# Two attention units scored in one TensorE visit, and a reordered prelude, in a pooled-attention plus two-FFN kernel

### What is the reference?

```python
k_p = k.reshape(B, H, Sp, pool, D).mean(axis=3)      # pool = 8, Sp = 72
v_p = v.reshape(B, H, Sp, pool, D).mean(axis=3)
scores = scale * np.matmul(q, k_p.transpose(0, 1, 3, 2))
scores = scores - np.max(scores, axis=-1, keepdims=True)
attn = np.exp(scores)
attn = attn / (np.sum(attn, axis=-1, keepdims=True) + 1e-09)
x = np.matmul(attn, v_p)                             # then laid out as tokens x 512
h = x @ w_in1;  y = (h - np.tanh(h)) @ w_out1
h = y @ w_in2;  out = (h * np.cos(h)) @ w_out2
```

### What was edited?

In tiles 0 to 6 the scores of the fifth unit are computed in chunk 9, right behind those of the fourth and after a wait for these, into PSUM columns behind them. Their probabilities go to an SBUF buffer of their own, and the `small` tile of maxima and sums grows by one slot. VectorE takes both maxima in chunk 9; ScalarE takes the fourth unit's exponentials in chunk 9 when both maxima are ready, and the fifth's in chunk 10, behind the activations of chunk 12. TensorE's turn of the fourth unit, in chunk 10, overwrites the shared banks and waits for the fifth's exponentials.

In `hidden` the order of the three products goes outside the loop over blocks, with x_lo last. In `output` of chunk 0 each bank takes its three products in a row, and g_lo is waited for ahead of the first. In the prelude the small loads of values (`load_rest`) are issued from ScalarE's queue at the start, GpSimd adds these up first, the units use other buffers, the values product of unit 0 stands ahead of the turn of unit 2, and there are other numbers of filler transposes (`keep_busy`).

```diff
+        probs_5th = sb("probs_5th", [P, PAIRS * SP])
-        FIRST_SET = [0, 1, 2, 3, 0]
+        FIRST_SET = [3, 1, 2, 0, 4]
+        FIFTH = 5
-        BETWEEN = (24, 14, 5)
+        BETWEEN = (24, 14, 8)
+        AFTER = (7, 6)
+        def fifth_at(j):
+            return j // 2 * 512 + (PAIRS + j % 2) * SP
...
             # hidden
-                for k in range(KB):
-                    if isinstance(t, int) and t == 0 and c == 0:
-                        pe.wait_ge(x_split, KB)
-                    elif c == 0:
-                        pe.wait_ge(x_split, KB * t + k + 1)
-                    for i, (w, x) in enumerate(((w_in_hi, x_hi), (w_in_hi, x_lo), (w_in_lo, x_hi))):
+                for i, (w, x) in enumerate(((w_in_hi, x_hi), (w_in_lo, x_hi), (w_in_hi, x_lo))):
+                    for k in range(KB):
+                        if c == 0 and i != 1:
+                            whole = isinstance(t, int) and t == 0
+                            if whole and i == 0:
+                                pe.wait_ge(x_split, 1)
+                            pe.wait_ge(x_hi_done if i == 0 else x_split, KB * (t + 1) if whole else KB * t + k + 1)
...
             # output
-                pe.wait_ge(g_hi_done, n + 1)
+                pe.wait_ge(g_hi_done if c else g_split, n + 1)
...
+                if c == 0:
+                    for j in range(KB):
+                        pe.wait_ge(y_free, KB * t + j + 1)
+                        product(j, w_out_hi, g_hi, start=True)
+                        product(j, w_out_hi, g_lo)
+                        last = product(j, w_out_lo, g_hi)
+                    last.then_inc(chunk_done, 1)
+                    return
...
             # TensorE body
                     if attend and c < 3 * UNITS and c % 3 == 0:
-                        scores(b, u)
+                        if u < UNITS - 1:
+                            scores(b, u)
+                        if u == UNITS - 2:
+                            pe.wait_ge(scores_done, UNITS * b + u + 1)
+                            scores(b, u + 1, FIFTH)
                     output(t, c, layer)
                     if attend and c % 3 == 1:
-                        turn(UNITS * b + u, 0, u == UNITS - 1)
+                        if u == UNITS - 2:
+                            pe.wait_ge(exp_done, UNITS * b + UNITS)
+                        if u == UNITS - 1:
+                            pe.wait_ge(x_staged, staged(b, u - 1))
+                        turn(UNITS * b + u, FIFTH if u == UNITS - 1 else 0, u == UNITS - 1)
...
             # ScalarE body, behind chunk1(t, c + 2)
-                    if attend and c < 3 * UNITS and c % 3 == 0:
-                        exps(m, 0, u == UNITS - 1)
+                    if attend and c % 3 == 0 and u < UNITS - 1:
+                        exps(m, 0, False, UNITS * (b + 1) if u == UNITS - 2 else None)
+                    if attend and c == 3 * (UNITS - 2) + 1:
+                        exps(m + 1, FIFTH, True)
...
             # VectorE body
-                    if attend and c < 3 * UNITS and c % 3 == 0:
-                        find_max(m, 0, c // 3 == UNITS - 1)
+                    if attend and c % 3 == 0 and c // 3 < UNITS - 1:
+                        find_max(m, 0, False, 2 if c // 3 == UNITS - 2 else 1)
+                    if attend and c == 3 * (UNITS - 2):
+                        find_max(m + 1, FIFTH, True)
...
             # TensorE prelude
-            keep_busy(h_ps[:, 0, 0:P], BETWEEN[0])
-            scores(0, 3, 3)
-            turn(0, 0)
-            for u in (1, 2):
-                pe.wait_ge(exp_done, u + 1)
-                keep_busy(att_ps[u][:, 0:P], BETWEEN[u])
-                turn(u, u)
-            values(0, 0, 0)
-            turn(3, 3)
-            values(0, 1, 1)
...
-            scores(0, 4, 0)
+            keep_busy(unit_ps[:, 0, 0:P], BETWEEN[0])
+            scores(0, 3, FIRST_SET[3])
+            turn(0, FIRST_SET[0])
+            pe.wait_ge(exp_done, 2)
+            keep_busy(att_ps[1][:, 0:P], BETWEEN[1])
+            turn(1, FIRST_SET[1])
+            pe.wait_ge(exp_done, 3)
+            keep_busy(att_ps[2][:, 0:P], BETWEEN[2])
+            values(0, 0, FIRST_SET[0])
+            turn(2, FIRST_SET[2])
+            values(0, 1, FIRST_SET[1])
+            turn(3, FIRST_SET[3])
...
+            scores(0, 4, FIRST_SET[4])
             hidden(0, 0, 0)
             hidden(0, 1, 0)
-            turn(4, 0, True)
-            values(0, 4, 0)
+            turn(4, FIRST_SET[4], True)
+            keep_busy(unit_ps[:, 0, 0:P], AFTER[0])
+            values(0, 4, FIRST_SET[4])
+            keep_busy(unit_ps[:, 0, 0:P], AFTER[1])
...
             # GpSimd prelude
+                pool.wait_ge(rest_loaded, 16 * HEADS)
+                rest_tree(0, 0)
+                place_rest(0)
                 pool.wait_ge(first_loaded[PAIRS + 1], 32)
...
             # ScalarE prelude
+            act.wait_ge(first_loaded[0], 16)
+            load_rest(act, 0)
```

More of the change, by code:

```diff
@@ L114, in pooled_attention_two_ffn_kernel @@
         table = sb("table", [P, 1])
-        small = sb("small", [P, 4, 5, HEADS])
+        small = sb("small", [P, 5, 5, HEADS])
         arena = sb("arena", [P, 5152])
+        probs_5th = sb("probs_5th", [P, PAIRS * SP])
         kv_raw = arena[:, 0:HALF * SEQ]
@@ L125, in pooled_attention_two_ffn_kernel @@
         sets = [arena[:, 2784:5152]] + [t[:, :, :].rearrange("p a b -> p (a b)") for t in (y_stage, x_raw)]
-        sets.append(fourth)
-        probs = [t[:, 0:NKEY] for t in sets]
+        sets += [fourth, sets[0], sets[0]]
+        probs = [t[:, 0:NKEY] for t in sets[0:4]] + 2 * [probs_5th[:, :]]
         parted = [t[:, NKEY:NKEY + BLOCKS * P] for t in sets]
@@ L134, in pooled_attention_two_ffn_kernel @@
                    sets[0][:, NKEY + 2 * BLOCKS * P:NKEY + 2 * BLOCKS * P + KB * P]]
-        FIRST_SET = [0, 1, 2, 3, 0]
+        FIRST_SET = [3, 1, 2, 0, 4]
+        SMALL = [0, 1, 2, 3, 4, 4]
+        FIFTH = 5
         y_ps = ctx.enter_context(nc.psum_tensor("y_ps", [P, KB, 512], F32))
@@ L139, in pooled_attention_two_ffn_kernel @@
         unit_ps = ctx.enter_context(nc.psum_tensor("unit_ps", [P, 2, 512], F32))
-        att_ps = [ps[:, 0:2, :].rearrange("p a b -> p (a b)") for ps in (unit_ps, y_ps, y_ps[:, 2:4, :], h_ps)]
+        att_ps = [ps[:, 0:2, :].rearrange("p a b -> p (a b)") for ps in (unit_ps, y_ps, y_ps[:, 2:4, :], h_ps, y_ps, unit_ps)]
         w1_loaded = [sem(f"w1_loaded{i}") for i in range(4)]
@@ L311, in main_rows, with load_rest @@
             return key_rows(b, a)[0:MAIN, half * HALF:(half + 1) * HALF, :]
+        def load_rest(eng, b):
+            for a in range(2):
+                for i in range(SIDE):
+                    eng.dma_start(rest_raw[a * MAIN + i * REST:a * MAIN + (i + 1) * REST, :],
+                                  key_rows(b, a)[MAIN:SP, i, :]).then_inc(rest_loaded, 16)
         @block.sync
@@ L351, in load_kv @@
                     return
[L352 to L359, removed]
+                load_rest(sp, b)
             def first_keys(j):
@@ L419, in body1 @@
                     store_x(b, 1)
+                    load_q(b, 4)
                     if prep:
                         load_kv(b + 1, 4)
-                    load_q(b, 4)
                     store_x(b, 2)
@@ L445, in _ @@
             first_values()
-            sp.wait_ge(zeroed, 4)
-            load_rest(0)
             load_w(sp, 0, 0)
@@ L516, in first_spread @@
             def first_spread():
+                pool.wait_ge(rest_loaded, 16 * HEADS)
+                rest_tree(0, 0)
+                place_rest(0)
                 pool.wait_ge(first_loaded[PAIRS + 1], 32)
                 vr = v_first[:, HALF:SIDE, :].rearrange("p i (q d) -> p i q d", q=POOL)
-                tree(0, 0, lambda i, j: vr[:, :, i:j, :],
+                tree(0, 3, lambda i, j: vr[:, :, i:j, :],
                      v_main[:, HALF:SIDE, :].rearrange("p i (o d) -> p i o d", o=1))
-                pool.wait_ge(rest_loaded, 16 * HEADS)
-                rest_tree(0, 3)
-                place_rest(0)
             def prepare(b):
@@ L609, in output @@
                 for j in range(early_banks):
-                    if c == 0:
-                        pe.wait_ge(y_free, KB * t + j + 1)
-                    product(j, w_out_hi, g_hi, start=c == 0)
+                    product(j, w_out_hi, g_hi)
                 for j in range(early_banks):
@@ L636, in scores @@
                     pe.wait_ge(turned_copied, m)
-                elif not isinstance(m, int) or m > KB:
+                elif (not isinstance(m, int) or m > KB) and u < UNITS - 1:
                     pe.wait_ge(x_staged, staged(b, u - 1))
-                elif m == KB:
-                    pe.wait_ge(x_split, 1)
+                elif isinstance(m, int) and m == KB:
+                    pe.wait_ge(x_split, 2)
                 pe.sem_inc(scores_begun, 1)
@@ L647, in scores @@
                         if u == UNITS - 1:
```

(125 more changed lines are left out.)

### What does the profiler show before the change?

How to read it: one execution, slowest core, us unless ns; L and a number is a source line. 1 busy time by engine, 2 the same in 40 slices (tenths; PEclk the granted TensorE clock), 3 DMA queues, 4 the chain that set the end, 5 groups by cost and what they waited for, 6 DMA issues and landing times.

```text
span 1695.1 us, 26199 instructions
## 1 busy us (share of the span) xinstructions
PE 1678.9 (99%) x9149; PEld 1368.1 (81%) x9149; DVE 1156.2 (68%) x1963; ACT 870.9 (51%) x1985; POOL 118.1 (7%) x151
## 2 busy tenths in 40 slices
PE   7999999999999999999999999999999999999999
PEld 6778777777877777788888888888888888888887
DVE  6987666666766666565778666667666766676665
ACT  6776566666666566654665343434343434333333
POOL 4312112020110200000000000000000000000000
PEclk9999999999999999999999999999999999999999
DMA  7632132131313211120333010101010100001000
GB/s 209 171 110 88 35 99 67 46 107 40 101 34 97 67 46 44 38 72 1 104 96 100 0 51 0 50 0 50 0 50 0 38 11 23 26 3 47 0 26 25
DMA packets 91864, 91.99 MB, mean 54 GB/s; under 512 B 9888, under 2 KB 61088, under 8 KB 91808
## 3 DMA queue, kind: packets, MB, share of 16 engines
q1 hardware_dynamic: 85088, 86.01, 16.7%
q10 hardware_dynamic: 6720, 5.24, 1.0%
HBM read 63.96 MB, written 27.26 MB: 54 GB/s over the span
## 4 chain that ended last, share of the span: by engine, by line
PE 97%; DVE 2%; DMA 0%; ACT 0%; issue 0%; SPq 0%; ACTq 0%
PE y_ps L605 46%; PE h_ps L590 46%; PE unit_ps L699 2%; PE unit_ps L663 1%; PE unit_ps L654 1%; DMA temps<-q_t 0%; PE unit_ps L683 0%; PE unit_ps L648 0%; DVE temps L997 0%; DVE w_los L973 0%; DVE g_lo L984 0%; PE h_ps L726 0%; DVE temps L1004 0%; DVE temps L994 0%; DVE small L1039 0%
## 5 line engine op out<-in xcount | busy, mean ns | idle before, releaser
L590 PE MATMUL h_ps<-x_hi,w_his 128*128 128x512 f32 x1152 | 454.7, 395 | 1.5 <-DVE x_lo L1073 1.0
L590 PE MATMUL h_ps<-x_hi,w_los 128*128 128x512 f32 x1152 | 448.9, 390 | 0.0
L590 PE MATMUL h_ps<-x_lo,w_his 128*128 128x512 f32 x1152 | 448.8, 390 | 0.0
L590 PEld LDWEIGHTS h_ps<-x_hi,w_his 128*128 128x128 f32 x1152 | 216.3, 188 | 51.4 <-issue 6.7
L590 PEld LDWEIGHTS h_ps<-x_hi,w_los 128*128 128x128 f32 x1152 | 216.1, 188 | 46.2
L590 PEld LDWEIGHTS h_ps<-x_lo,w_his 128*128 128x128 f32 x1152 | 216.4, 188 | 43.3
L821 ACT ACTIVATE temps<-temps 128x512 f32<-128x512 f32 x144 | 91.2, 633 | 285.0 <-DVE temps L1022 285.0
L994 DVE TENSOR_TENSOR temps<-temps,h_ps 128x512 f32<-128x512 f32 x144 | 98.9, 687 | 199.4 <-ACT temps L807 199.3
L984 DVE TENSOR_TENSOR g_lo<-temps,g_hi 128x512 fp32r<-128x512 f32 x288 | 203.6, 707 | 21.8 <-ACT g_hi L791 16.9
L799 ACT ACTIVATE temps<-h_ps 128x512 f32<-128x512 f32 x144 | 86.1, 598 | 232.7 <-PE h_ps L590 224.2
L1012 DVE TENSOR_SCALAR temps<-temps 128x512 f32<-128x512 f32 x144 | 61.4, 427 | 199.4 <-ACT temps L817 199.3
(11 more groups left out here) (144 smaller groups left out, 2075.9 us busy)
## 6 DMA issues: line engine op xcount, KB each, us to landing
arena<-q_t SPq DMA_DIRECT2D x38, 256.0 KB, 3.5
y_t<-y_stage SPq DMA_DIRECT2D x36, 256.0 KB, 2.2
x_raw<-y_t SPq DMA_DIRECT2D x36, 256.0 KB, 3.6
out<-y_stage SPq DMA_DIRECT2D x36, 256.0 KB, 2.2
x_raw<-x_t SPq DMA_DIRECT2D x32, 256.0 KB, 3.5
arena<-k_t SPq DMA_DIRECT2D x14, 576.0 KB, 4.1
arena<-v SPq DMA_DIRECT2D x28, 256.0 KB, 3.8
arena<-w_in SPq DMA_DIRECT2D x16, 256.0 KB, 2.8
```

What stands on the lines that cost most here:

```text
L590: last = pe.matmul(h_ps[:, c % 2, :], w[:, c, k, :], x[:, k, :], start=(k == 0 and i == 0), stop=(k == KB - 1 and i == 2))
```

### What were the times without the change?

| | before |
|---|---|
| time, median of 3 runs | 1697.14 us |
| profiled execution: time, span | 1696.78 us, 1695.1 us |
| TensorE matmul busy | 1678.9 us (99% of the span) |
| VectorE busy | 1156.2 us (68%) |
| ScalarE busy | 870.9 us (51%) |
| GpSimd busy | 118.1 us (7%) |
| chain that ended last, by engine | PE 97%, DVE 2% |
| granted TensorE clock, mean | 0.999 |

### What did the forecast say?

TensorE was taken to bound the kernel, so its waits in tiles 0 to 6 are lost seven times. Sum: 1697.1 + 9.1 - 0.7 - 2.8 = 1702.7 us, range 1698 to 1707 us.

### Did it help?

Run time stayed within half a per cent, up by 0.47%.

The changed kernel takes 1702.81 us (median of 5 runs, 1701.77 to 1706.64) against 1697.14 us (median of 5 runs, 1695.21 to 1697.51): ratio 1.0047, 95% interval 1.0036 to 1.0059. It is slower by 5.7 us, near the 1702.7 us that was forecast. The two longest of its runs, 1706.27 and 1706.64 us, had a mean granted clock of 0.999, the other three 1.000.

A forecast was written before the change was run, and what follows sets the result against it.

The forecast's parts named there:

- The merged visit: Tiles 0 to 6, fifth unit's scores beside the fourth's: 0.1 us saved, seven times, 0.7 us in all.
- The wait at the turn: Fourth unit's turn, chunk 10: TensorE idles about 1.3 us for the fifth's exponentials; seven batches, 9.1 us lost.
- The prelude: Before the tiles: waits of 2.32 us (turn of unit 2) and 1.03 us (first hidden product); 2.8 of 3.35 us saved.
- The reordered outputs of chunk 0 change nothing: Output of chunk 0: reordering its products changes nothing where TensorE never waited; no size in the sum.
- The switch into and out of a visit: TensorE, fifth unit's score visit: only this goes by merging, at most about 0.3 us a batch, partly given back.
- The rival that did not happen: Turn of the fourth unit: fifth's exponentials come in time, about 1693.5 us; faster by over 0.2% had chance 0.09.

### Why was the prediction right?

**Main cause: the turn of the fourth unit waits for exponentials that stand too late in ScalarE's program, 1.42 us in each of seven tiles, 9.9 us in all.** The merged visit made the fourth unit's turn (its transpose on TensorE), which overwrites the shared PSUM banks, depend on the fifth unit's exponentials. In the changed kernel these stood in ScalarE's program behind the activations of chunk 12, which themselves wait for a hidden product that TensorE finishes only one chunk of output ahead of the turn. With only these four exponentials moved ahead of those activations the kernel took 1693.18 us instead of 1702.81 us, the wait vanished, and the period of a tile went from 101.07 to 99.65 us. With two of the four moved, the wait halved from 1.22 to 0.62 us, and the kernel took 1699.92 us.

**The wait at the turn, predicted 1.3 us a tile, 9.1 us in all: right, a little small.** It was read off two engines' timelines before the change: the end of the cast to g_hi of chunk 12, plus four exponentials 0.30 us apart, against the time at which the turn used to start. The longer visit moved both engines alike, as was assumed: the cast started 0.40 us behind the start of the last four products before (207.97 and 207.57 us) and 0.39 us after (205.69 and 205.30 us). In the changed kernel the turn came 1.37 us later behind its product than before (2.29 us for 0.92 us from start to start), and the product behind the turn started 0.52 us after it where it was 0.46 or 0.47 us without a wait, which makes 1.42 us.

How to read such a wait: its idle time in the list is 1.22 us, and 8.6 us for all seven, while the tile is longer by 1.42 us. TensorE's busy time, 1678.9 us before and 1678.8 us after, shows nothing at all. The Trainium skill, page "Perfetto Trace Analysis", says in its opening note that for judging how close a kernel is to roofline matmul busy time "is a bad metric, because matmuls are pipelined". The trace agrees as far as it goes: busy time did not move, idle times gave 8.6 us, and differences of starts gave the 9.9 us.

**The merged visit, predicted to save 0.7 us: no saving shown.** With the visits merged and no wait at the turn a tile is 99.65 us, with separate visits 99.59 us: 0.06 us more a tile, 0.4 us in seven. The fifth unit's 16 score matmuls hold TensorE for 0.65 us (514.19 to 514.84 us), just as long as the fourth's 32 (494.20 to 494.86 us), and that time stays. The switch into and out of a visit, which the prediction put at no more than 0.3 us without naming a row, is about 0.24 us: from 513.18 to 515.89 us are 2.71 us, of which two groups of four products take 0.91 us each and the scores 0.65 us. The new wait uses that up: in the merged visit the fifth's scores start 1.01 us behind the fourth's (197.24 and 196.23 us), which hold TensorE for only 0.66 us. The medians, 1693.18 us merged and 1694.11 us apart, would say 0.9 us saved, but the runs with a mean granted clock of 1.000 alone have 1693.1 and 1692.2 us, 0.9 us the other way; each kernel scatters by more than that from run to run, while the period of a tile repeats to 0.01 us within a trace, except for the last one, which is up to 0.1 us shorter.

**The prelude, predicted to save 2.8 us: right that it saves, the size in part luck.** With the new prelude and order of products, but the units' scores apart as before, the kernel's ratio to before was 0.9983 (0.9973 to 0.9992), 2.9 us of 1697.14. No run has the one without the other. In the profiled executions the first hidden product starts 3.9 us earlier (26.67 for 30.60 us). The prediction counted two waits, ahead of the turn of unit 2 and ahead of that product. It did not speak of the clock, which was part of it: before, TensorE idled 2.32 and then 1.23 us there, and the granted clock read 0.50 from 24 to 26 us; in the changed kernel's profile it read 1.00 throughout. The values of unit 0 took 1.91 us before (23.02 to 24.93 us) and 1.17 us after, the turn of unit 3 held TensorE for 1.26 us before and 0.69 us after: 0.74 + 0.57, 1.3 of the 3.9 us.

The clock also divides the timed runs. The kernel before had a mean granted clock of 0.997 to 0.999 in all of its 25 runs, with a median of 1696.67 us. With the new prelude and the scores apart, five of ten runs had 1.000 and a median of 1692.2 us, 4.5 us less; the other five had 0.999 and a median of 1696.1 us, only 0.6 us less. So the 2.9 us lie between two outcomes, neither of them near 2.8 us. What happened in the prelude of the runs at 0.999 is not shown; the trace kept of that kernel is of a run at 1.000.

**"The reordered outputs of chunk 0 change nothing": not quite.** The second layer had a wait of 0.8 us in all there, in the weight loads, before the change and none after it. TensorE's list of waits does not show it; the weight loads' row does. The time agrees: from the start of the first layer's last output to that of the kernel's last product TensorE took 781.33 us before (909.74 to 1691.07) and 780.58 us after (915.45 to 1696.03). These 0.75 us are part of what the new prelude and order of products saved.

**Sum.** In medians, step by step: the new prelude and order of products take 1696.67 to 1694.11 us, merging the visits without the wait 1694.11 to 1693.18 us, and the late exponentials 1693.18 to 1702.81 us: -2.6, -0.9 and +9.6, together 6.1 us, or 5.7 us against the 1697.14 us of the first comparison. Of these only the last stands clear of the scatter by far; in runs with a mean granted clock of 1.000 it reads 1693.1 to 1702.7 us, 9.5 us. That the forecast came within 0.1 us of the median is partly luck: the wait was put 0.8 us too small, the merge's saving is not in the traces, the prelude's saving was 4.5 or 0.6 us by the clock of the run, and the changed kernel's own times spread over 5 us.

**The rival that did not happen.** The other way for the time to come out was that the fifth's exponentials were ready in time, with some 1693.5 us. They were not, because ScalarE's start of chunk 12 hangs on the same TensorE product that sets when the turn is due: ScalarE's work from there, 203.68 to 207.53 us, ended 1.31 us behind the time at which the turn could have started (205.30 us and the 0.92 us from before). With the exponentials moved ahead of chunk 12, which is another kernel, they are in time, and it took 1693.18 us.

### What carries over to other kernels?

When a step on the engine that bounds the kernel gets a new wait, look where the awaited work stands in the other engine's program order, not how busy that engine is: ScalarE was busy only half of the time here, and still cost 9.9 us, because four short instructions stood behind activations that depended on the bounding engine itself. Moving them into the gap just ahead, where ScalarE waited for TensorE, gave 9.6 us back. Read the loss from the period of the loop, from start to start, before crediting the idle time that a list of waits shows.

### What did the runs show of the hardware?

In the trace of the kernel before the granted clock fell in the prelude; in those of the changed kernel and its three variants it read 1.00 there. Before, TensorE idled 2.32 us and, one turn later, 1.23 us, and the clock read 0.50, the level of 1.2 GHz, from 24 to 26 us; 1.00, 2.4 GHz, came back with the products that followed. In the changed kernel the longest idle time there was 1.09 us and the clock stayed at 1.00. With two of the four exponentials moved there was one idle time of 2.8 us there, and the clock stayed at 1.00 all the same, so the length of one idle time does not settle it. The Trainium skill, page "TensorE: Matmul & The Clock Gate", section "Part 1: The HAM clock gate", lists 1.2 and 2.4 GHz under "The two states you'll see". The windows agree: 0.50 and 1.00 stand where one level fills them, and 0.72 and 0.93 are neighbours of a change.

The 16 score matmuls of the fifth unit held TensorE as long (0.65 us) as the 32 of the fourth (0.66 us). By the code the 16 pair each half of the input partitions with one half of the output partitions, the 32 with both. So halving a unit's rows did not shorten its visit.
